# Gate logits of six token tiles made on VectorE as row products, in a fused attention, channel-mixing and expert kernel

**Profile.** The page is one execution under the profiler, slowest core; times in us unless marked ns, Lnnn a source line. Parts: engine busy times, 40 slices in busy tenths (PEclk is TensorE's granted clock), DMA queues, the critical chain, the costliest instruction groups (busy, mean ns, idle before and its releaser), DMA issues.

```text
span 608.8 us, 9641 instructions
## 1 busy us (share of the span) xinstructions
PE 587.0 (96%) x3282; PEld 516.9 (85%) x3283; DVE 279.0 (46%) x623; ACT 242.6 (40%) x423; POOL 125.2 (21%) x160
## 2 busy tenths in 40 slices
PE   4999999999999999999999999999999999999994
PEld 4999898988889989899989988987788788778783
DVE  6566476544421131211232357549227845784711
ACT  6988685333211111120111332332127654773521
POOL 2999991000000000000000000010312213131121
PEclk9999998999999999999999999999999999999998
DMA  8586721542001000100004151264116948494011
GB/s 320 221 311 262 292 96 38 174 137 70 0 1 53 0 1 0 53 1 0 1 26 165 70 205 37 87 211 169 62 43 212 337 142 289 148 346 167 30 41 33
DMA packets 25178, 73.87 MB, mean 121 GB/s; under 512 B 2815, under 2 KB 4367, under 8 KB 25136
## 3 DMA queue, kind: packets, MB, share of 16 engines
q1 hardware_dynamic: 22128, 65.37, 30.2%
q0 software_dynamic: 2592, 7.62, 3.7%
q10 hardware_dynamic: 416, 0.33, 0.2%
HBM read 67.02 MB, written 7.08 MB: 122 GB/s over the span
## 4 chain that ended last, share of the span: by engine, by line
PE 80%; POOL 7%; DVE 4%; issue 3%; DMA 2%; ACT 1%; SPq 1%; DVEq 1%; ACTq 0%; POOLq 0%
PE bank L506 65%; POOL k_parts L1857 3%; POOL q_parts L1854 2%; DVE wbuf L668 2%; PE bank L550 2%; PE bank L1195 2%; PE bank L1562 2%; DMA q_raw<-in_qT_dram 2%; PE bank L573 2%; POOL k_parts L1865 1%; PE bank L1574 1%; PE bank L1596 1%; PE bank L587 1%; PE bank L1595 1%; PE bank L1162 1%
## 5 line engine op out<-in xcount | busy, mean ns | idle before, releaser
L506 PE MATMUL bank<-uT,wbuf 128*128 128x384 f32 x768 | 148.6, 342 | 0.0
L506 PE MATMUL bank<-wbuf,hid 128*128 128x512 f32 x576 | 145.3, 397 | 0.0
L506 PEld LDWEIGHTS bank<-uT,wbuf 128*128 128x128 f32 x768 | 137.3, 189 | 7.8 <-issue 3.3
L506 PEld LDWEIGHTS bank<-wbuf,hid 128*128 128x128 f32 x576 | 105.6, 188 | 20.4 <-issue 0.7
L759 ACT ACTIVATE hid<-bank 128x384 fp32r<-128x384 f32 x64 | 31.5, 492 | 224.0 <-PE bank L506 224.0
L803 DVE SCALAR_TENSOR_TENSOR hid<-bank,hid 128x384 fp32r<-128x384 f32 x64 | 35.7, 558 | 174.7 <-ACT hid L759 174.7
L506 PE MATMUL bank<-wbuf,hT 128*128 128x512 f32 x360 | 90.6, 399 | 2.3 <-DVE hT L1331 2.3
L506 PE MATMUL bank<-wbuf,xT 128*128 128x512 f32 x360 | 88.8, 394 | 0.0
L506 PEld LDWEIGHTS bank<-wbuf,hT 128*128 128x128 f32 x360 | 65.2, 188 | 15.8 <-DVE wbuf L668 2.0
L506 PEld LDWEIGHTS bank<-wbuf,xT 128*128 128x128 f32 x360 | 66.3, 188 | 13.1
L1767 DVE CUSTOM_DVE_ANT_0 TS<-bank,bias 128x256 f32<-128x256 f32 (+1 forms) x96 | 34.6, 399 | 30.9 <-PE bank L1562 30.7
(11 more groups left out here) (227 smaller groups left out, 619.8 us busy)
## 6 DMA issues: line engine op xcount, KB each, us to landing
raw<-in_w_dram SPq DMA_DIRECT2D x32, 512.0 KB, 3.3
late_raw<-in_w_dram SPq DMA_DIRECT2D x32, 512.0 KB, 5.6
raw<-in_w_ch_dram SPq DMA_DIRECT2D x16, 512.0 KB, 3.9
k_raw<-in_kT_dram SPq DMA_DIRECT2D x7, 960.0 KB, 4.8
vs<-in_vw_dram SPq DMA_DIRECT2D x8, 715.0 KB, 7.6
q_raw<-in_qT_dram SPq DMA_DIRECT2D x7, 768.0 KB, 6.6
mixed<-x SPq DMA_DIRECT2D x12, 256.0 KB, 2.1
q_raw<-in_qT_dram SPq DMA_DIRECT2D x3, 256.0 KB, 4.5
```

The lines of the kernel that those rows point to most:

```text
L506: last = pe.matmul(dst, lhs[a], rhs[b_], start=start and i == 0, stop=stop and i == 2)
```

**Starting point.**

- time, median of 3 runs: 610.84 us (610.84 to 611.06)
- the profiled execution: 610.67 us
- its span in the trace: 608.8 us
- PE busy: 587.0 us (96%)
- DVE busy: 279.0 us (46%)
- ACT busy: 242.6 us (40%)
- POOL busy: 125.2 us (21%)
- mean granted TensorE clock: 0.994

**Computes.**

```python
def _moe2_ref(x, w_gate, w_local, w1, w2):
    logits = np.einsum('bsd,de->bse', x, w_gate)                    # 8 gate columns
    local_gate = 1 / (1 + np.exp(-np.einsum('bsd,de->bse', x, w_local).squeeze(-1)))   # a ninth
    for b, s in tokens_in_order:
        fresh_e = argmax(logits[b, s])
        e = fresh_e if s == 0 or local_gate[b, s] < 0.5 else prev_e
        p = softmax(logits[b, s])
        out[b, s] = p[e] * (np.maximum(x[b, s] @ w1[e], 0.0) @ w2[e])
```

**Patch.** For tiles 0 to 5 (blocks 0 and 1) the turns and the logit products leave PE. `is_u2` and `is_logit` now hold only in the last block, so for tiles 6 to 8. DVE makes each of the nine columns of these six tiles by one `tensor_tensor_reduce`: tile times a gate's row, summed along the channels, with the sum read out into one column of `LG` and the elementwise product written to bank 7, where nothing reads it. The gate rows are a new input, `gate_rows`, each gate column repeated on all 128 partitions; SP loads eight of them into `raw` and the ninth into `u2T` after the last weight split of block 0. There are 54 such reductions, three in a step: in block 1 in f = 4 to 12, in block 2 in f = 1 to 9. Each is followed by a wait for itself. They stand behind the low part of the ReLU and ahead of `add_mix` and `keep_u_lo` of the step. `guess`, `guess_sum` and `sort` move from f = 7, 9, 13 to f = 10, 12, 14 of block 2, and SP's first expert loads wait for all 54 sums too. ACT's six copies of the turned tiles are gone.

```diff
         def is_u2(kb, f):
-            return BLK * (kb - 1) + f - 2 if kb and f in (2, 3, 4) else None
+            return BLK * (kb - 1) + f - 2 if kb == NB - 1 and f in (2, 3, 4) else None
 
         def is_logit(kb, f):
-            return BLK * (kb - 1) + f - 3 if kb and f in (3, 4, 5) else None
+            return BLK * (kb - 1) + f - 3 if kb == NB - 1 and f in (3, 4, 5) else None
+
+        def row_logits_at(kb, f):
+
+            k = 3 * (f - (4 if kb == 1 else 1))
+            return range(k, k + 3) if 1 <= kb < NB - 1 and 0 <= k < BLK * NG else ()
...
             def keep_u2(j, event):
                 act.wait_ge(ut_done, event + 1)
-                if j:
-                    act.wait_ge(lg_done, j)
+                act.wait_ge(*((lg_done, j - GUESS) if j > GUESS else (lg_step, GUESS * NG)))
...
+            def row_logit(kb, k):
+                j, e = BLK * kb + k // NG, k % NG
+                if k == 0 and kb == 0:
+                    dve.wait_ge(gates_in, 32)
+                    dve.wait_ge(h1_lo, B)
+                if k == 0:
+                    dve.wait_ge(u2_done, BLK * (kb + 1))
+                gate = raw[:, e // 2, e % 2 * DM:(e % 2 + 1) * DM] if e < E else u2T[:, :]
+                dve.tensor_tensor_reduce(bank[7][:, :], x[:, j, :], gate, 1.0, 0.0, ALU.mult, ALU.add,
+                                         LG[:, j, e:e + 1]).then_inc(lg_step, 1)
+                dve.wait_ge(lg_step, BLK * NG * kb + k + 1)
...
                     if f == 0 and kb:
                         add_block(kb - 1)
-                    if f == 6 and kb:
+                    for k in row_logits_at(kb, f):
+                        row_logit(kb - 1, k)
+                    if f == 6 and kb == NB - 1:
                         keep_logits(kb - 1)
                     if (j := is_mix(kb, f)) is not None:
                         add_mix(dve, j)
@@
-                        if f == GUESS_SUM_AT + 4:
+                        if f == GUESS_SUM_AT + 2:
                             router.sort()
...
-        GUESS_SUM_AT, EXP_AT = 9, 7
+        GUESS_SUM_AT, EXP_AT = 12, 7
...
+            sp.wait_ge(lo_split, 2 * UNITS)
+            sp.dma_start(raw[:, :, :].rearrange("p u n -> p (u n)"), gate_rows[:, 0:E * DM]).then_inc(gates_in, 16)
+            sp.dma_start(u2T[:, :], gate_rows[:, E * DM:NG * DM]).then_inc(gates_in, 16)
             for j in range(NT - 2 * BLK):
                 store_mixed(j)
+            sp.wait_ge(lg_step, GUESS * NG)
             sp.wait_ge(order_ready, 1)
             e_of = [sp.value_load(order[0:1, r:r + 1], min_val=0, max_val=E - 1) for r in range(2)]
             for i in range(RAW):
-                sp.wait_ge(lo_split, 2 * UNITS - RAW + i + 1)
                 load_expert_unit(0, e_of[0], i)
```

More of the change, by code:

```diff
@@ L41, in when, with build @@
             emit()
-def build(nc, qT, kT, vw, limits_of, moe_U, moe_V, w_ch1, w_ch2, w_gate, w1, w2, out):
+def build(nc, qT, kT, vw, limits_of, moe_U, moe_V, w_ch1, w_ch2, w_gate, gate_rows, w1, w2, out):
     PAIRS, _, _, S = qT.shape
@@ L302, in build @@
         lg_out = sem("lg_out")
+        lg_step = sem("lg_step")
+        gates_in = sem("gates_in")
         late_ready = sem("late_ready")
@@ L538, in u_event @@
         def u_event(j):
-            kb = j // BLK
-            return j if kb < 1 else j + BLK * (kb - 1)
+            return j
         def u2_event(j):
-            kb = j // BLK
-            return j + BLK * min(kb + 2, NB)
+            return NT + j - GUESS
         def project(pe, b, t):
@@ L583, in logit @@
                 kb, lt = divmod(j, BLK)
-                if kb and lt == 0:
-                    pe.wait_ge(lg_out, kb)
+                if lt == 0:
+                    pe.wait_ge(lg_step, GUESS * NG)
                 for c in range(DC):
@@ L786, in add_block @@
                     dve.tensor_tensor(x[:, j, :], x[:, j, :], bank[lt][:, :], ALU.add).then_inc(u2_done, 1)
+            def row_logit(kb, k):
[9 more added lines that the diff above has]
+                dve.wait_ge(lg_step, BLK * NG * kb + k + 1)
             def keep_logits(kb):
-                dve.wait_ge(lg_done, BLK * (kb + 1))
+                dve.wait_ge(lg_done, BLK * (kb - 1))
                 dve.tensor_copy(LG[:, BLK * kb:BLK * (kb + 1), :], bank[7 if kb < NB - 1 else 1][:, 0:BLK * NG].rearrange(
                     "p (t e) -> p t e", t=BLK)).then_inc(lg_out, 1)
-                dve.wait_ge(lg_out, kb + 1)
+                dve.wait_ge(lg_out, kb - 1)
             dve.wait_ge(lo_split, 1)
@@ L1526, in _ @@
             sp.wait_ge(u2_out, 16 * (NT - BLK))
-            sp.wait_ge(lg_out, NB - 1)
+            sp.wait_ge(lg_out, 1)
             for i in range(RAW, UNITS):
@@ L1925 @@
         "gates": gates.reshape(dm // P, P, -1).transpose(1, 0, 2),
+        "gate_rows": _np.tile(gates.T.reshape(1, -1), (P, 1)),
         "w1": inputs["moe2_w1"],
```

**Effect.**

| | before | after |
|---|---|---|
| time, median | 610.84 us (609.70 to 611.06, 4 runs) | 602.54 us (602.33 to 604.78, 4 runs) |
| span of the profiled run | 608.8 us | 600.5 us |
| PE busy | 587.0 us | 578.4 us |
| DVE busy | 279.0 us | 318.5 us |

A forecast was written before the change was run, and what follows sets the result against it. PE was taken to bound the kernel. PE's saving of 7.88 us plus 0 for DVE's reductions and the rest gave 610.84 - 7.88 = 603.0 us; the forecast's own range was 602.2 to 604.1, the full range up to 607.0.

The forecast's parts named there:

- What bounds the kernel: Blocks 1 and 2, 180 to 330 us: PE always busy at full clock, so PE time removed comes off the end.
- What PE saves: Turns and logit products leaving f = 2 to 5 of blocks 1 and 2: 3.94 us per block, 7.88 us in all.
- What a reduction costs: One 512-column reduction on DVE: 0.61 plus 0.08 for the sum's read plus 0.03 gap, 0.72 us; 54 are 39 us.
- The bound from above: Dearest price allowed for one DVE reduction: 0.79 if the read waits for the main record, plus 0.07 for PSUM output, 0.86 us.
- Whether it fits: Three reductions, 2.16 us, ahead of `add_mix`, awaited by PE's next turn at five places: 0.20 us to spare, cost nothing.
- the limit: Longest single reduction before `add_mix` makes PE's five turns late: 0.79 us; past it each turn loses three times the excess.
- The rest: ACT's and DVE's dropped copies, moved guess and sort, gate-row loads and expert loads: all hidden, costing nothing.
- Late turns: Rival, chance 0.08: reductions of 0.87 to 1.12 us make five PE turns late by 1.2 to 5 us; 604.1 to 608.
- Half throughput: Rival, chance 0.10: two SBUF sources with a sum halve DVE's pace, 1.24 us per reduction; turns lose 6.8 us, 609.8.
- DVE as the bound: Rival, chance 0.05: reductions above 1.24 us lengthen nine insertion-free steps by 3 x (t - 1.24) each, plus late turns; 616.5 at 1.4.
- My sign for it: Sign that DVE is the bound: bare steps, those with no turn or logit insertion on PE, longer than 4.19 us.
- Lost to transfers: Rival, chance 0.05: expert units land too late or later stages don't move with PE; 2 to 4 us back, 605 to 607.

The follow-up runs named there:

- the repeat: Changed kernel run again unaltered, on one chip beside two of its variants: 603.51 us, ratio 0.9883 to the kernel before, a gain of 610.96 - 603.51 = 7.45 us.
- the kernel with the fourth reduction: Changed kernel with one more reduction, its sum thrown away, ahead of `add_mix` in the five steps with a mix: 606.87 us, ratio 0.9945 to the kernel before.

**Why the prediction was right.**

- **What bounds the kernel.** Right. PE filled both stretches before and after, and the kernel with the reductions added and nothing removed took the time of before.
- **What PE saves.** 7.88 us forecast from the starts of the up products, 7.95 measured in the stretch. The time fell by 8.30 with the tenths outside it, which are in part chance, and by 7.45 in the repeat.
- **What a reduction costs.** Mis-sized: 0.72 forecast, 0.79 measured. The term that was off is the read of the sum, 0.08 taken from rows with an SBUF output; with the PSUM output it is 0.14. The bound from above, 0.86, held. The main part, worked out from 128 and 256 columns, was right to 0.01. No row of before had this output.
- **Whether it fits.** The right place was named, but the forecast of "nothing" held by luck. I took 0.15 us from release to matmul; the kernel with the fourth reduction shows 0.05. That makes the limit (2.36 + 0.10) / 3 = 0.82 instead of 0.79, by the times of f = 9 and 10 that I had used. The reduction, forecast at 0.72, came out at 0.79, right on my limit. At the turn of f = 8 the matmul starts 212.29 - 212.20 = 0.09 behind `add_mix`, so 0.04 us was to spare there for three reductions, where 0.20 was forecast. A fourth reduction cost 3.86 us. Of the signs I had named, two did not come: reductions 0.72 apart, and `add_mix` done 0.2 us ahead of need.
- **The rest.** Gate rows and expert units were hidden, with the slack as forecast (13.6 us against 13.7).
- **The rivals.** Late turns: the mechanism is real (the fourth reduction) but its point was not reached. Half throughput: excluded, since 512 columns with two SBUF sources take 0.689 us. DVE as the bound: real with doubled reductions, and priced too low, 21.2 against 29.2 us. The waits were 19.3 of it; PE's clock, which the formula left out, 9.9. My sign for it was wrong as well: the bare steps of block 1 stayed at 4.19, and the backlog showed at the turns. Lost to transfers: the expert units were not late, and the 0.32 us lost in the expert stage was not traced.

**What to carry to other kernels.**

Price work that leaves the bound engine by the starts of the repeated large operation around it, in a step with and a step without; the difference held here to 0.1 us, where PE's busy time fell by 8.6. Then, on the engine that receives the work, look not at its busy share but at what stands behind the new work in its list and who waits for that: `add_mix` had 2.4 us of slack and lost nearly all, while DVE was half idle. Put what others wait for ahead of what nobody waits for; the same reduction cost 3.86 us on one side of `add_mix` and nothing on the other.

**What the runs showed of the hardware.**

- A reduction on DVE that writes its products to PSUM has a dearer read of its sum: 0.14 us against 0.08 with an SBUF output, all else equal.
- Two fp32 sources in SBUF with a sum run at the pace of one in PSUM: 0.422 and 0.421 us for 256 columns.
- A DVE instruction's sum is read 0.61 us after the start of a reduction whose own record lasts 0.69: the records of neighbours overlap, so list times come from starts.
- After a wait of 5.22 us PE's granted clock was 0.50 (1.2 GHz) and a down product took 4.19 us instead of 2.24. Two waits of 2.13 us in the same run were followed by 1.00 and by 0.78, so these runs give no plain rule. Over the stretch the lower clock cost 9.9 us beside 19.3 of waiting.
- The clock also fell to 0.50 at some 400 us in some launches and not in others, where PE was busy, behind 24 thin matmul records (9 columns) in 2.95 us. Such a dip goes with about 1 us of time: the six matmuls behind them took 2.91 us instead of 1.62.
